# Attention with one fp32 product per row tile that turns the values back into rows and makes the gate's logits

**Profiler page.** One profiled execution on the slowest core, in us unless ns is written; L12 is line 12 of the kernel. 1 busy time (PEld: TensorE's weight loads), 2 busy tenths in 40 slices (PEclk: granted clock), 3 DMA queues, 4 the chain that ended last, 5 costly groups with the idle time before them and its releaser, 6 DMA issues.

```text
span 1087.8 us, 17615 instructions
## 1 busy us (share of the span) xinstructions
PE 992.3 (91%) x5658; PEld 779.8 (72%) x5659; DVE 458.9 (42%) x1167; ACT 317.4 (29%) x798; POOL 340.8 (31%) x493
## 2 busy tenths in 40 slices
PE   5999999993209999999999996999999999999998
PEld 3666666662107888888888875988888888888887
DVE  5667676764334444544544443532212112212111
ACT  3766667671132232222310003621111110111110
POOL 4855555530365575464730003420001001000000
PEclk9999999996559999999999997999999999999999
DMA  6655444454394565454631336001002002001001
GB/s 159 141 131 128 117 126 120 119 180 143 123 310 148 149 204 163 123 168 138 187 96 40 119 111 220 5 30 29 1 1 78 1 1 78 1 1 39 1 1 39
DMA packets 114513, 107.85 MB, mean 99 GB/s; under 512 B 64958, under 2 KB 75494, under 8 KB 114446
## 3 DMA queue, kind: packets, MB, share of 16 engines
q1 hardware_dynamic: 93102, 63.61, 20.1%
q10 hardware_dynamic: 18432, 33.56, 10.5%
q0 software_dynamic: 2912, 9.81, 2.7%
HBM read 78.19 MB, written 23.52 MB: 94 GB/s over the span
## 4 chain that ended last, share of the span: by engine, by line
PE 68%; POOL 2%; DMA 1%; DVE 1%; issue 1%; ACT 0%; POOLq 0%
PE ps_hm L1235 19%; PE ps_ym L1251 14%; PE ps_h L933 13%; PE ps_y L948 13%; PE ps_z L1251 4%; PE ps_t L969 2%; PE ps_z L954 2%; POOL xs_dram L645 2%; PE ps_x L917 1%; PE ps_ut L1221 1%; PE ps_u L1212 0%; DMA xs_dram<-x_rows,slot_tok 0%; DMA xs<-xs_dram 0%; DMA x<-ys_dram,slot_flat 0%; DVE x L1117 0%
## 5 line engine op out<-in xcount | busy, mean ns | idle before, releaser
L1135 DVE SCALAR_TENSOR_TENSOR hT_lo<-ps_hm,hT_hi 128x512 fp32r<-128x512 f32 (+1 forms) x80 | 51.0, 638 | 254.4 <-ACT hT_hi L1190 254.4
L1190 ACT ACTIVATE hT_hi<-ps_hm 128x512 fp32r<-128x512 f32 (+1 forms) x80 | 44.4, 556 | 299.8 <-PE ps_hm L1235 299.7
L1235 PE MATMUL ps_hm<-uT_hi,wa_hi 128*128 128x512 f32 (+1 forms) x320 | 120.6, 377 | 1.4 <-DVE uT_lo L1109 1.4
L1235 PE MATMUL ps_hm<-uT_hi,wa_lo 128*128 128x512 f32 (+1 forms) x320 | 119.8, 374 | 0.0
L1235 PE MATMUL ps_hm<-uT_lo,wa_hi 128*128 128x512 f32 (+1 forms) x320 | 119.6, 374 | 0.0
L1057 POOL DMA_INDIRECT x<-ys_dram,slot_flat x18 | 17.2, 956 | 293.6 <-DMA out_y<-x 184.7
L933 PE MATMUL ps_h<-xwa_hi,xT_hi 128*128 x200 | 90.5, 453 | 4.3 <-issue 4.3
L746 POOL TENSOR_TENSOR xwa_lo<-xw_raw,xwa_hi 128x512 fp32r<-128x512 f32 x56 | 71.6, 1291 | 55.8 <-ACT xwa_hi L787 55.4
L1251 PE MATMUL ps_ym<-wb_lo,hT_hi 128*128 128x512 f32 x224 | 87.7, 392 | 0.0
L1251 PE MATMUL ps_ym<-wb_hi,hT_lo 128*128 128x512 f32 x224 | 87.5, 390 | 0.0
L1251 PE MATMUL ps_ym<-wb_hi,hT_hi 128*128 128x512 f32 x224 | 87.4, 390 | 0.0
(11 more groups left out here) (197 smaller groups left out, 1894.1 us busy)
## 6 DMA issues: line engine op xcount, KB each, us to landing
xw_raw<-in_w ACTq DMA_DIRECT2D x128, 256.0 KB, 3.1
cum_bc<-cum_dram SPq DMA_DIRECT2D x32, 288.0 KB, 3.8
xs_dram<-zero SPq DMA_DIRECT2D x1, 6900.0 KB, 23.2
xs<-xs_dram SPq DMA_DIRECT2D x25, 276.0 KB, 3.9
ys_dram<-ys SPq DMA_DIRECT2D x25, 256.0 KB, 2.3
x_rows<-x_pair SPq DMA_DIRECT2D x16, 320.0 KB, 3.2
out_y<-x SPq DMA_DIRECT2D x18, 256.0 KB, 2.1
q_raw<-in_q SPq DMA_DIRECT2D x32, 128.0 KB, 3.1
```

Of the source, the lines that this page charges most:

```text
L1135: nc.vector.scalar_tensor_tensor(hT_lo[g % RING][:, 0:w], ps_h[g % 2][:, 0:w], 0.0, hT_hi[g % RING][:, 0:w], ALU.max, ALU.subtract).then_i ...
L1190: nc.scalar.activation(hT_hi[g % RING][:, 0:w], ps_h[g % 2][:, 0:w], ACT.Relu).then_inc(h_hi_done, 1)
L1235: ins = nc.tensor.matmul(ps_h[g % 2][:, 0:w], wp[:, c, P * m:P * (m + 1)], up[:, c, 0:w], start=(j == 0), stop=(j == len(products) - 1))
```

**Starting point.**

| of the kernel before | |
|---|---|
| median of three runs | 1090.25 us |
| the profiled execution | 1089.59 us, span 1087.8 us |
| TensorE matmul busy | 992.3 us (91%) |
| TensorE weight loads busy | 779.8 us (72%) |
| VectorE / ScalarE / GpSimd busy | 458.9 / 317.4 / 340.8 us |
| first and last store of `x_pair` | 39.3 us, 252.2 us |
| product of `oT` with the unit matrix, first 300 us, 128 rows | 64 instructions, 20.2 us busy |
| product of `oT` with the gate's columns, first 300 us | 160 instructions, 21.1 us busy |

**Reference program.**

```python
attn = np.exp(scores)
attn = attn / (np.sum(attn, axis=-1, keepdims=True) + 1e-09)
x = np.matmul(attn, v)                       # [4, 8, 576, 64]
...
x = x.transpose(0, 2, 1, 3).reshape(B, S, H * D)
logits = np.einsum('bsd,de->bse', x, w_gate)                 # 512 x 8
local_gate = 1.0 / (1.0 + np.exp(-np.einsum('bsd,de->bse', x, w_local).squeeze(-1)))
...  # the expert of each row is picked from logits and local_gate
```

**Modification.**

`wg_split` (gate columns, laid out per head) becomes `turner`: for each of the four pairs of a batch a 128 x 146 matrix, for each head 64 columns of the unit matrix and 9 gate columns. The turn of a tile is now an fp32 product with `turner` in place of a transpose, its result 146 columns wide; `part_logits` is gone. VectorE scales all 146 columns into a wider `x_pair`, and `add_logits` copies the gate part of a whole pair from there. The store of a pair is two transfers, one for each head, in place of one.

```diff
-T_LAG, V_LAG, O_LAG, L_LAG = 2, 4, 5, 6
+T_LAG, V_LAG, O_LAG = 2, 4, 5
+PART = HD + GATES
...
-    x_pair = [sb(f"x_pair{n}", [P, NT, P]) for n in range(2)]
+    x_pair = [sb(f"x_pair{n}", [P, NT, 2, PART]) for n in range(2)]
...
-    wg_split = sb("wg_split", [P, DC, 2, GATES])
+    turner = sb("turner", [P, PPB, 2, PART])
...
                 sp.wait_ge(normed, NT * (i + 1))
-                sp.dma_start(x_rows[:, i // PPB, :, P * (i % PPB):P * (i % PPB + 1)], x_pair[i % 2][:, :, :]).then_inc(x_out[i % 2], 16)
+                for h in range(2):
+                    at = P * (i % PPB) + HD * h
+                    sp.dma_start(x_rows[:, i // PPB, :, at:at + HD], x_pair[i % 2][:, :, h, 0:HD]).then_inc(x_out[i % 2], 16)
...
-                    act.wait_ge(l_ps, i - 1)
+                    act.wait_ge(o_ps, NT * (i - 2) + t + 1)
...
                 if t == 0 and i >= 2:
-                    dve.wait_ge(x_out[n], 16 * (i // 2))
-                nc.vector.tensor_tensor(x_pair[n][0:r, t, :].rearrange("p (h d) -> p h d", h=2),
-                                        ps_r[0:r, 0:P].rearrange("p (h d) -> p h d", h=2),
-                                        rsum[0:r, n, t, :].unsqueeze(2).to_broadcast([r, 2, HD]), ALU.mult).then_inc(normed, 1)
+                    dve.wait_ge(x_out[n], 32 * (i // 2))
+                    dve.wait_ge(parted, i - 1)
+                nc.vector.tensor_tensor(x_pair[n][0:r, t, :, :], ps_r[0:r, 0:2 * PART].rearrange("p (h d) -> p h d", h=2),
+                                        rsum[0:r, n, t, :].unsqueeze(2).to_broadcast([r, 2, PART]), ALU.mult).then_inc(normed, 1)
 
             def add_logits(i):
-                dve.wait_ge(l_ps, i + 1)
                 c = i % PPB
+                dve.wait_ge(normed, NT * (i + 1))
                 if i and c == 0:
-                    dve.wait_ge(l_sum, 2 * (i // PPB))
-                for j, (r, a, b) in enumerate(((P, 0, END), (LAST, END, NT))):
-                    ins = nc.vector.tensor_tensor(
-                        parts[0:r, a:b, :, 2 * c:2 * c + 2].rearrange("p t g h -> p t h g"),
-                        ps_r[0:r, 2 * GATES * a:2 * GATES * b].rearrange("p (t h g) -> p t h g", h=2, g=GATES),
-                        rsum[0:r, i % 2, a:b, :].unsqueeze(3).to_broadcast([r, b - a, 2, GATES]), ALU.mult)
-                    ins.then_inc(l_out, 1)
+                    dve.wait_ge(l_sum, i // PPB)
+                nc.vector.tensor_copy(parts[:, :, :, 2 * c:2 * c + 2].rearrange("p t g h -> p t h g"),
+                                      x_pair[i % 2][:, :, :, HD:PART]).then_inc(parted, 1)
                 if c == PPB - 1:
-                    dve.wait_ge(l_out, 2 * (i + 1))
-                    for r, a, b in ((P, 0, END), (LAST, END, NT)):
-                        nc.vector.tensor_reduce(logits[0:r, i // PPB, a:b, :], parts[0:r, a:b, :, :], AX.X, ALU.add).then_inc(l_sum, 1)
+                    dve.wait_ge(parted, i + 1)
+                    nc.vector.tensor_reduce(logits[:, i // PPB, :, :], parts[:, :, :, :], AX.X, ALU.add).then_inc(l_sum, 1)
...
-            nc.vector.memset(wg_split[:, :, :, :], 0.0).then_inc(wg_zeroed, 1)
+            nc.vector.memset(turner[:, :, :, :], 0.0).then_inc(turner_zeroed, 1)
+            dve.wait_ge(turner_zeroed, 1)
             dve.wait_ge(wg_in, 16)
-            dve.wait_ge(wg_zeroed, 1)
             for h in range(2):
-                nc.vector.tensor_copy(wg_split[HD * h:HD * (h + 1), :, h, :], wg[HD * h:HD * (h + 1), :, :]).then_inc(wg_done, 1)
+                head = slice(HD * h, HD * (h + 1))
+                nc.vector.tensor_copy(turner[head, :, h, 0:HD], ident[head, head].unsqueeze(1).to_broadcast([HD, PPB, HD])).then_inc(turner_done, 1)
+                nc.vector.tensor_copy(turner[head, :, h, HD:PART], wg[head, :, :]).then_inc(turner_done, 1)
...
                 if O_LAG <= g < TILES + O_LAG:
                     scale_rows(*divmod(g - O_LAG, NT))
-                if t == 0 and i >= 2:
-                    add_logits(i - 2)
+            add_logits(PAIRS - 1)
...
                 pe.wait_ge(v_out, g + 1)
-                if t == 1 and i:
-                    pe.wait_ge(l_out, 2 * i)
-                elif t == 3 and i + 2 < PAIRS:
+                if t == 3 and i + 2 < PAIRS:
                     pe.wait_ge(qk_end_out, i + 3)
                 elif g:
                     pe.wait_ge(normed, g)
-                nc.tensor.transpose(ps_r[0:ROWS[t], 0:P], oT[i % 2][:, P * t:P * t + ROWS[t]], ident).then_inc(o_ps, 1)
-
-            def part_logits(i):
-                pe.wait_ge(v_out, NT * (i + 1))
-                pe.wait_ge(normed, min(NT * (i + 1) + 1, TILES))
-                pe.wait_ge(wg_done, 2)
-                for t in range(NT):
-                    ins = nc.tensor.matmul(ps_r[0:ROWS[t], 2 * GATES * t:2 * GATES * (t + 1)], oT[i % 2][:, P * t:P * t + ROWS[t]],
-                                           wg_split[:, i % PPB, :, :], start=True, stop=True)
-                ins.then_inc(l_ps, 1)
+                if g == 0:
+                    pe.wait_ge(turner_done, 4)
+                nc.tensor.matmul(ps_r[0:ROWS[t], 0:2 * PART], oT[i % 2][:, P * t:P * t + ROWS[t]], turner[:, i % PPB, :, :],
+                                 start=True, stop=True).then_inc(o_ps, 1)
...
-                if t == 0 and i >= 2:
-                    part_logits(i - 2)
```

More of the change, by code:

```diff
@@ L103, in attention @@
     zeroed, relued, cum_done, cumT_ps, cumT_done = (sem(x) for x in ("zeroed", "relued", "cum_done", "cumT_ps", "cumT_done"))
-    wg_zeroed, wg_done, mask_done = sem("wg_zeroed"), sem("wg_done"), sem("mask_done")
+    turner_zeroed, turner_done, mask_done = sem("turner_zeroed"), sem("turner_done"), sem("mask_done")
     mask_link = sem("mask_link")
@@ L109, in attention @@
     sums_moved, rsum_link, normed = sem("sums_moved"), sem("rsum_link"), sem("normed")
-    l_ps, l_out, l_sum = sem("l_ps"), sem("l_out"), sem("l_sum")
+    parted, l_sum = sem("parted"), sem("l_sum")
     q_pair, k_pair, v_pair = (x.rearrange("b (c h) s d -> (b c) s h d", h=2) for x in (q, k, v))
@@ L175, in _ @@
             for done in x_out:
-                sp.wait_ge(done, 8 * PAIRS)
+                sp.wait_ge(done, 16 * PAIRS)
         @block.gpsimd
@@ L325, in _ @@
             ins.then_inc(cumT_done, 1)
-            nc.vector.memset(logits[:, :, :, :], 0.0)
             for buf in x_pair:
-                nc.vector.memset(buf[:, :, :], 0.0)
+                nc.vector.memset(buf[:, :, :, :], 0.0)
             nc.vector.memset(zero[:, :], 0.0).then_inc(zeroed, 1)
             dve.wait_ge(zeroed, 1)
-            for g in range(TILES + L_LAG):
+            for g in range(TILES + O_LAG):
                 i, t = divmod(g, NT)
@@ L336, in _ @@
                         evict_qk(i + 1)
+                if t == 0 and i >= 2:
+                    add_logits(i - 2)
                 if O_LAG <= g < TILES + O_LAG:
                     scale_rows(*divmod(g - O_LAG, NT))
-                if t == 0 and i >= 2:
-                    add_logits(i - 2)
+            add_logits(PAIRS - 1)
         @block.tensor
```

**Outcome.** The kernel now needs 0.62% less time.

The changed kernel takes 1084.73 us (median of 6 runs, 1083.34 to 1085.34) against 1090.51 us for the kernel before (6 runs). The ratio of the runs is 0.9938, 95% interval 0.9923 to 0.9953: 0.62% faster. The two medians lie 5.8 us apart, which is 0.53% and within the interval.

A forecast was written before the change was run, and what follows sets the result against it. TensorE's queue was taken to bound attention. A net 0.4 to 0.6 us a pair over 15 pairs (6 to 9 us), with 0.6 and about 0.5 us lost, was summed to 7 us off 1090.25: 1083 us, range 1079 to 1090.

The forecast's parts named there:

- TensorE sets the pace: Middle of attention: TensorE's matmuls busy 39.14 of 40 us, VectorE and ScalarE under 28, so work leaving TensorE's queue saves time.
- The freed wait of VectorE: Attention, each pair: VectorE has slack and loses its wait for the gate's product; the prediction gave this no size.
- The gate's product holds TensorE for 1.29 us a pair: Attention, between turned probabilities and next scores: taking out the gate's product frees 1.29 us of TensorE once in a pair.
- Five turns cost 0.7 to 0.9 us more: Attention, each pair: five turns become two passes of 146 columns instead of one of 128, together 0.7 to 0.9 us dearer.
- The net: Attention, each pair: gate's product removed less the dearer turns, a gain of 0.4 to 0.6 us.
- The number of pairs: Attention: the net gain counted over the 15 pairs before the last, 6 to 9 us.
- the larger setup of the unit and gate columns: Setup of the unit and gate columns: larger than before, about 0.5 us lost.
- No gain at the end of attention and 0.6 us lost, by the second issue of the last store: From last scaling to routing: no gain, since the last store ends it nearly as late; its second issue loses 0.6 us.
- The later stages only move forward: Stages after attention: they only move forward, with no gain or loss of their own counted.
- The other side (1096 us): Attention: 80 turns each 0.35 us dearer, doubled store pieces holding up loads, 1096 us; slower by over 0.5% had chance 0.07.

**Why the prediction was right.**

The prediction was 1083 us, between 1079 and 1090, and faster by over 0.5%; measured were 1084.73 us, 0.62% faster, with an interval of 0.47% to 0.77% (0.53% between the medians).

- **The main cause.** The kernel became faster because the gate's product left TensorE's queue, which sets most of the pace in attention: the period of a head pair fell from 14.78 to 14.16 us. The product had held 1.19 us of it (median, from its own start to the start of the next scores); the wider turns take back 0.54 us and small shifts 0.02. With the wide turn alone, and the gate's product kept, the period was 15.32 us and the kernel took 1101.12 us; with the product put back into the changed kernel, read by nobody, it took 1102.83 us.
- **"TensorE sets the pace."** Right for the gain. The freed wait of VectorE is not the gain: the unread product, for which VectorE doesn't wait, cost 18.1 us. It is not the whole truth of a pair, though. TensorE's matmuls count as busy for 39.14 of 40 us before and for 39.45 after, but their ends are modelled, and their starts show two places in each pair of the kernel before where TensorE waits for VectorE's scaling: in front of the turn of tile 0 and in front of the gate's product.
- **"The gate's product holds TensorE for 1.29 us a pair."** A little high; 1.19 us from start to start. The 1.29 us were read from the modelled end of the turned probabilities (159.07) to the next scores (160.36), and so took in the 0.1 us before the product's start at 159.18, in which TensorE waited for the scaling that ended at 159.07. Leaving out the product gave 1.16 us a pair.
- **"Five turns cost 0.7 to 0.9 us more."** Too high for the pair: 0.54 us. The first estimate of one turn, 0.18 us, was right: three of the five turns cost 0.16 to 0.18 us each. The other two cost under 0.02 us, since their second pass runs where TensorE would have waited for the scaling anyway: from the scores of the last tile to the turn of tile 0 it is 3.54 us with the transpose and 3.55 with the product, and from that turn to the gate's product 1.30 us with either. The sum did not have it that part of the cost hides.
- **The net.** Both terms were a little too high, and the net of 0.4 to 0.6 us a pair met 0.62 since the two errors partly cancelled. That the total came within 2 us is in part luck of this kind.
- **The number of pairs.** The sum gave the net gain to 15 pairs. The first pairs pay for the wide turn before any gate product was due: at the turn of q for pair 2 the changed kernel was 1.43 us late. Three dearer turns lie before that point, about 0.5 us of it. The other 0.9 us was there before the first wide turn (at 27.40 us, the transpose of the kernel before at 26.52): TensorE's durations stayed long until 23.5 us in this trace. Two other executions with the same program up to there made the first turn at 26.23 and 26.60 us. The wide turn alone and the store in one transfer, whose programs differ a little, made it at 27.35 and 27.48. So this part varies from one execution to the next with nothing changed in the program; whether the change has a share in it, single traces can't say. For the larger setup of the unit and gate columns 0.5 us were counted; q was in `qT` no later than before (its copy starts at 10.64 us, before at 10.80), so the setup itself delayed nothing there.
- **"No gain at the end of attention and 0.6 us lost, by the second issue of the last store."** The size was near (the stretch from the last scaling to the routing grew by 0.97 us, from 6.15 to 7.12), the reason was incomplete. This stretch is set by the 6.9 MB zero fill of the scatter's target: it is issued behind the store of pair 13, lands 22.5 us later, and the last stores come in behind it. In five kernels with quite different last steps, the routing started 2.5 to 2.8 us after the fill had landed. So the product and the sums that left the very end bought nothing; the gain that counts is what was there when the fill was issued, 5.46 us, and the second issue of the store ahead of it takes 0.67 us of the 6.13 us that this store had gained (231.65 to 225.52). With the store in one transfer again the issue distance between store and fill fell from 1.34 to 0.68 us; the kernel took 1085.12 us, no less than with two, since the second scaling instruction that this needs made each period 0.05 us longer. The Trainium skill, page "DMA: Bandwidth & Descriptors", section "Queues, rings and completion order", says that on each DMA engine a queue's descriptors are taken up in ring order. The traces are in line with it: with the fill issued ahead of one more store, the first half of that store landed 19.0 us after its issue, where the median is 2.6, and VectorE waited 8.10 us for its buffer; the kernel took 1091.41 us.
- **"The later stages only move forward."** By the medians yes (5.8 us gained, 5.94 us at the start of the routing). The single profiled execution lost 1.7 us of it behind the first scatter; that this is chance of the scatter's and the weights' transfers is only argued, no run isolates it.
- **The other side (1096 us).** It needed 0.35 us a turn and loads held up by smaller store pieces. A turn cost at most 0.18 us, 0.108 on average; with the store in one transfer the period was 14.21 us against 14.16, and no stretch of a pair became shorter, so the pieces held nothing up that the traces show.

**What to carry to other kernels.**

Where one engine is busy for 98% of a stage, price a change by that engine's queue first, but from the distance of starts and one stretch after the other. Five small products with a weight load for each pass held 1.19 us here, although they stream only 18 columns. A second fp32 pass of 146 columns cost 0.16 to 0.18 us where the queue ran without a wait, and nothing in the two stretches whose end another engine sets. A busy share of 98% doesn't show such stretches, since the ends of matmuls are modelled; here a start that in every pair lay the same 0.10 or 0.15 us behind the end of VectorE's scaling showed them.
Then look for what was issued at a fixed point and ends at its own pace: here a 22.5 us fill, whose issue time and not the last arithmetic set the end of the stage. Moving such a transfer earlier only helps if nothing behind it in the same queue holds a buffer that is soon needed again.

**What the runs showed of the hardware.**

- Products with 18 moving columns are not cheap: 10 passes, eight with 128 x 128 weights and two with 128 x 64, took 1.19 us from their start to that of the next scores, 0.12 us each, and 8 transposes of 128 columns in the changed kernel 156.15 - 155.18 = 0.97 us, 0.12 us each too. In the kernel before, the weight loads of these 10 passes are a solid 1.19 us of TensorE's loader, so the loads and not the columns are likely their price; no run varied the columns.
- An issue on the sync engine's queue can itself stall behind a large transfer: one half of the store took 4.08 us to issue in the changed kernel, where the median is 0.648, and 10.43 us in the kernel with the fill moved. The line of the changed kernel (fastest, median and slowest issue in ns):

```profile
L147 SPq DMA_DIRECT2D x_rows<-x_pair x32: 593/648/4080, 41.0 to 245.9; - x32
```

- TensorE's durations early in a launch differ from run to run. In the changed kernel the four turns of q took 1.11 us at 21.20 (first fence), in the kernel with the fill moved, whose program is the same up to there, 0.66 us at 21.05 (second fence). The granted clock of these stretches reads 1.00 in the records at either pace, so the rows don't say what changed at 21 to 23.5 us:

```profile
21.20 1.11 PE L351 MATMUL ps_s<-ident,q_raw 128*128 128x128 f32 x4
22.11 1.06 PE L351 MATMUL ps_s<-ident,k_raw 128*128 128x128 f32 x4
```

```profile
21.05 0.66 PE L351 MATMUL ps_s<-ident,q_raw 128*128 128x128 f32 x4
21.55 0.60 PE L351 MATMUL ps_s<-ident,k_raw 128*128 128x128 f32 x4
```

The first turn of values comes at 27.40 us in the one and at 26.23 in the other. This moves about 1 us of a launch without any change in the kernel, a sixth of the gain measured here.
